# First head's operands written by engines, loads moved ahead, constant matmuls at the start

### What is the reference?

```python
# q, k, v: (2, 8, 768, 64) f32; proj: (64, 6)
q_bits = einsum('bhsd,dk->bhsk', q, proj) > 0        # the same for k
bucket = sum(bits * 2**arange(6), axis=-1)
mask = q_bucket[:, :, :, None] == k_bucket[:, :, None, :]
scores = where(mask, q @ k.T / sqrt(64), -1e9)
attn = softmax(scores)                               # denominator + 1e-9
x = (attn @ v) as (1536, 512)
x = (h * tanh(softplus(h))) @ w_out,  h = x @ w_in   # 512 -> 2048 -> 512
out = (P(h) / Q(h)) @ w_out2,  h = x @ w_in2         # cubic over |quadratic|
```

### What does the change do?

The first head's (pair 0, head 0) six operand parts are copied by engines in place of DMAs: two by ACT, one by DVE, three by POOL. Its code rows go from `code` to `qa` by ACT and, times -BIG, to `ka` by POOL, per half of the columns, so `scale_code(0)` is no longer ahead of them; it now runs after all parts are there, for the second head. SP issues the load of v at the start, then the second head's six copies, then the load of pair two's q and k, then the second head's code. PE runs 16 matmuls on a tile of ones before the first `bit_sums` and 8 between these and the first scores, into a bank (`ps_o`) that is written anew before it is read. The tile of ones lies in `y_f`, unused then.

```diff
@@ -54,6 +54,8 @@
 XL = 2
 SETUP = 7
 DIST = 128
+PARTS_ACT, PARTS_DVE, PARTS_POOL = 4, 1, 5
+WARM = (16, 8)
 
 
 def constant_table():
@@ -91,6 +93,7 @@
         w_raw = sb("w_raw", [P, 2, 2, 512], F32)
         y_f = sb("y_f", [P, KT, HALF], F32)
         w_a = sb("w_a", [P, WRES, 4, 512], F32R)
+        ones = y_f[:, 0, 0:(P + HALF) // 2].bitcast(BF16)
         ab = sb("ab", [P, 8], F32)
         cst = sb("cst", [P, 4], F32)
 
@@ -146,6 +149,8 @@
         spread = [sem("spread_even"), sem("spread_odd")]
         bit_mm = sem("bit_mm")
         code_ok, z_ok = sem("code_ok"), sem("z_ok")
+        part_act, part_dve, part_pool = sem("part_act"), sem("part_dve"), sem("part_pool")
+        warm_ok = sem("warm_ok")
         vh_ok, v_ok = sem("vh_ok"), sem("v_ok")
         s_ok = sem("s_ok")
         mx_ok = sem("mx_ok")
@@ -368,17 +373,16 @@
             sp.dma_start(pj[:].rearrange("p n m -> p (n m)"), proj).then_inc(pj_ld, 16)
             load_qk(0)
             sp.dma_start(tab[:], table).then_inc(tab_ld, 16)
+            load_v(0)
+            sp.sem_inc(spread[0], DIST)
             for n in range(2):
                 sp.wait_ge(qk_hi, n + 1)
                 for part in ((0, 1), (3, 4))[n]:
-                    spread_part(0, part)
+                    spread_part(1, part)
                 sp.wait_ge(qk_lo, n + 1)
-                spread_part(0, (2, 5)[n])
-            load_v(0)
+                spread_part(1, (2, 5)[n])
+            load_qk(1)
             sp.wait_ge(code_ok, 1)
-            spread_code(0)
-            load_qk(1)
-            spread_head(0, 1)
             spread_code(1)
             sp.dma_start(ab[:, 0:4], coef_a.partition_broadcast(P)).then_inc(c_ld, 16)
             sp.dma_start(ab[:, 4:6], coef_b.partition_broadcast(P)).then_inc(c_ld, 16)
@@ -431,7 +435,11 @@
 
             def scores(i, s, t):
                 h = 2 * i + s
-                if t == 0:
+                if first(i, s) and t == 0:
+                    pe.wait_ge(part_act, PARTS_ACT)
+                    pe.wait_ge(part_dve, PARTS_DVE)
+                    pe.wait_ge(part_pool, PARTS_POOL)
+                elif t == 0:
                     pe.wait_ge(spread[s], DIST * i + DIST)
                 if not (first(i, s) and t < 2):
                     pe.wait_ge(mx_ok, h * QT + t - 1)
@@ -478,11 +486,18 @@
                 if part == 2:
                     z.then_inc(pv_ok, 1)
 
+            def warm_up(count):
+                for m in range(count):
+                    mm(ps_o[:, 0:HALF], ones[:, 0:P], ones[:, P:P + HALF], start=True, stop=True)
+
             def prologue():
+                pe.wait_ge(warm_ok, 1)
+                warm_up(WARM[0])
                 pe.wait_ge(c_dve, SETUP)
                 for n in range(2):
                     for half, bank in enumerate((ps_r, ps_t[:, 0, :])):
                         bit_sums(0, half, n, bank)
+                warm_up(WARM[1])
                 for t in range(3):
                     scores(0, 0, t)
 
@@ -643,6 +658,14 @@
                 for n, (hi, raw) in enumerate(((q_hi, q_raw), (k_hi, k_raw))):
                     act.wait_ge((q_ld, k_ld)[n], 16)
                     fn(hi[:], raw[:], ACT.Copy, scale=-SCALE if n == 0 else 1.0).then_inc(qk_hi, 1)
+                act.wait_ge(qk_hi, 2)
+                fn(ka[0:D, 0, :], k_hi[0:D, :].bitcast(F32), ACT.Copy).then_inc(part_act, 1)
+                fn(qb[0:D, 0, :], q_hi[0:D, :].bitcast(F32), ACT.Copy).then_inc(part_act, 1)
+                act.wait_ge(z_ok, 2)
+                for half in range(2):
+                    act.wait_ge(r_ok, half + 1)
+                    fn(qa[D:D + ROWS, 0, half_cols[half]], code[0:ROWS, half_cols[half]].bitcast(F32),
+                       ACT.Copy).then_inc(part_act, 1)
                 exp(0, 0, 0)
                 exp(0, 0, 1)
 
@@ -826,6 +849,7 @@
                 tt(y_f[:, 2 + c, :], x_f[:, c, :], bank[:, 0:HALF], ALU.mult).then_inc(r_ok, 1)
 
             def prologue():
+                nc.vector.memset(ones, 1.0).then_inc(warm_ok, 1)
                 nc.vector.memset(cst[:, 0:1], 2.0).then_inc(c_dve, 1)
                 nc.vector.memset(cst[:, 2:3], 1e-9).then_inc(c_dve, 1)
                 nc.vector.memset(cst[:, 1:2], 1.0 + 1e-6).then_inc(c_dve, 1)
@@ -841,6 +865,9 @@
                     dve.wait_ge(qk_hi, n + 1)
                     stt(lo[:], raw[:], -SCALE if n == 0 else 1.0, hi[:].bitcast(F32),
                         ALU.mult, ALU.subtract).then_inc(qk_lo, 1)
+                dve.wait_ge(qk_lo, 2)
+                nc.vector.tensor_scalar(kb[0:D, 0, :], k_lo[0:D, :].bitcast(F32), 1.0, None,
+                                        ALU.mult).then_inc(part_dve, 1)
                 dve.wait_ge(tab_ld, 16)
                 bucket_bits(0, 0)
                 bucket_bits(0, 1, ps_t[:, 0, :])
@@ -981,7 +1008,21 @@
                 pool.sem_inc(xl_ok, XL)
                 nc.gpsimd.memset(qa[D:P, :, :].bitcast(F32), 0.0).then_inc(z_ok, 1)
                 nc.gpsimd.memset(ka[D:P, :, :].bitcast(F32), 0.0).then_inc(z_ok, 1)
+                for n, (dst, src, sent, value) in enumerate(((qa[0:D, 0, :], q_hi, qk_hi, 1), (qb[D:P, 0, :], q_lo, qk_lo, 1),
+                                                             (kb[D:P, 0, :], k_hi, qk_hi, 2))):
+                    pool.wait_ge(sent, value)
+                    if n:
+                        pool.wait_ge(part_pool, n)
+                    ts(dst, src[0:D, :].bitcast(F32), 1.0, 1.0, ALU.mult, ALU.mult).then_inc(part_pool, 1)
                 pool.wait_ge(z_ok, 2)
+                for half in range(2):
+                    pool.wait_ge(r_ok, half + 1)
+                    pool.wait_ge(part_pool, 3 + half)
+                    ts(ka[D:D + ROWS, 0, half_cols[half]], code[32:32 + ROWS, half_cols[half]].bitcast(F32), -BIG, 1.0,
+                       ALU.mult, ALU.mult).then_inc(part_pool, 1)
+                pool.wait_ge(part_act, PARTS_ACT)
+                pool.wait_ge(part_dve, PARTS_DVE)
+                pool.wait_ge(part_pool, PARTS_POOL)
                 scale_code(0)
                 split_v(0, 0)
```

### Where does the old version spend its time?

The page is one execution under the profiler, slowest core; times in us unless marked ns, Lnnn a source line. Parts: engine busy times, 40 slices in busy tenths (PEclk is TensorE's granted clock), DMA queues, the critical chain, the costliest instruction groups (busy, mean ns, idle before and its releaser), DMA issues.

```text
span 816.6 us, 14970 instructions
## 1 busy us (share of the span) xinstructions
PE 776.9 (95%) x4368; PEld 730.6 (89%) x4368; DVE 732.6 (90%) x843; ACT 614.6 (75%) x1257; POOL 616.1 (75%) x575
## 2 busy tenths in 40 slices
PE   4899999999999999999999999998999999999997
PEld 4799999999988988999999999987888999999995
DVE  3688889888886999999799889999999999998996
ACT  2688888888886677766667676787878778777774
POOL 2556686677624999998699879989987777776774
PEclk8899999999999999999999999999999999999999
DMA  7637556565620232000000002222101001001001
GB/s 197 160 83 182 144 123 170 138 147 128 135 60 1 78 104 78 2 1 1 0 0 0 0 1 78 78 78 78 53 1 40 1 1 39 0 0 39 0 0 39
DMA packets 35753, 50.13 MB, mean 61 GB/s; under 512 B 3840, under 2 KB 20480, under 8 KB 35712
## 3 DMA queue, kind: packets, MB, share of 16 engines
q1 hardware_dynamic: 35712, 49.63, 23.5%
HBM read 26.42 MB, written 3.15 MB: 36 GB/s over the span
## 4 chain that ended last, share of the span: by engine, by line
PE 35%; POOL 16%; DVE 11%; issue 3%; ACT 2%; POOLq 0%; DVEq 0%; ACTq 0%
DVE t_d L895 7%; PE bank L540 6%; PE bank L541 6%; PE bank L539 6%; POOL t_u L1017 4%; POOL t_g L1020 4%; POOL g_lo L1037 3%; PE bank L566 3%; PE bank L568 3%; PE bank L567 3%; PE bank L574 3%; PE bank L575 3%; PE bank L576 3%; POOL w_b L1055 2%; DVE t_g L898 2%
## 5 line engine op out<-in xcount | busy, mean ns | idle before, releaser
L1037 POOL TENSOR_TENSOR g_lo<-t_g,g_hi 128x384 fp32r<-128x384 f32 x128 | 131.9, 1031 | 71.7 <-ACT g_hi L719 71.7
L885 DVE RECIPROCAL t_d<-t_d 128x384 f32<-128x384 f32 x64 | 162.6, 2541 | 8.7 <-ACT t_d L698 8.5
L895 DVE RECIPROCAL t_d<-t_d 128x384 f32<-128x384 f32 x64 | 162.3, 2537 | 1.3 <-POOL t_d L1029 1.3
L800 DVE TENSOR_SCALAR_CACHE_REDUCE prob<-ps_s 128x768 f32<-128x768 f32 x96 | 91.7, 955 | 23.9 <-PE ps_s L440 20.4
L719 ACT ACTIVATE g_hi<-t_g 128x384 fp32r<-128x384 f32 x128 | 66.8, 522 | 55.3 <-DVE t_g L898 52.9
L541 PE MATMUL bank<-x_hi,w_b 128*128 (+1 forms) x320 | 108.0, 337 | 0.0
L540 PE MATMUL bank<-x_lo,w_b 128*128 (+1 forms) x320 | 107.9, 337 | 0.0
L539 PE MATMUL bank<-x_hi,w_b 128*128 (+1 forms) x320 | 107.9, 337 | 0.0
L606 ACT ACTIVATE prob<-prob,nmax 128x768 f32<-128x768 f32 x96 | 90.4, 942 | 12.3 <-DVE prob L800 12.3
L811 DVE TENSOR_TENSOR pt_lo<-ps_t,pt_hi 128x384 fp32r<-128x384 f32 x160 | 81.5, 550 | 12.4 <-ACT pt_hi L624 11.7
L624 ACT ACTIVATE pt_hi<-ps_t 128x384 fp32r<-128x384 f32 x160 | 70.0, 491 | 28.7 <-PE ps_t L455 28.3
(11 more groups left out here) (123 smaller groups left out, 2305.5 us busy)
## 6 DMA issues: line engine op xcount, KB each, us to landing
w_raw<-moe_w_in_dram SPq DMA_DIRECT2D x32, 256.0 KB, 2.7
w_raw<-moe_w_out_dram SPq DMA_DIRECT2D x32, 256.0 KB, 2.7
q_raw<-q_dram SPq DMA_DIRECT2D x8, 384.0 KB, 4.2
k_raw<-k_dram SPq DMA_DIRECT2D x8, 384.0 KB, 4.6
qb<-q_hi SPq DMA_DIRECT2D x16, 192.0 KB
qa<-q_hi SPq DMA_DIRECT2D x16, 192.0 KB
qb<-q_lo SPq DMA_DIRECT2D x16, 192.0 KB
kb<-k_hi SPq DMA_DIRECT2D x16, 192.0 KB
```

Source lines behind the costliest of these rows:

```text
L800: nc.vector.tensor_scalar(prob[:, t % 3, :].rearrange("p (o k) -> p o k", o=2), ps_s[:, t % 2, :, 0:HALF], MASKED, FAR, ALU.min, ALU.min, ...
L885: nc.vector.reciprocal(t_d[:, j, :], t_d[:, j, :]).then_inc(rc_ok, 1)
L895: nc.vector.reciprocal(t_d[:, j, :], t_d[:, j, :]).then_inc(rc_ok, 1)
L1037: tt(g_lo[:, f % 4, :], t_g[:, f % 2, :], g_hi[:, f % 4, :].bitcast(F32), ALU.subtract).then_inc(gl_ok, 1)
```

### How fast was the old version?

| | |
|---|---|
| median of 3 runs | 818.8 us (818.66 to 820.35) |
| profiled execution | 818.42 us, span 816.6 us |
| busy share of the span | PE 95%, DVE 90%, ACT 75%, POOL 75% |
| granted TensorE clock, mean | 0.992 |
| DMA, mean over the span | 61 GB/s |

### Did it help?

Change in run time: -1.2%.

| | before | after |
|---|---|---|
| median | 818.73 us (817.13 to 820.35, 4 runs) | 808.65 us (808.23 to 808.98, 4 runs) |
| profiled execution / its span | 818.42 / 816.6 us | 808.23 / 806.4 us |

The ratio is 0.9876, 95% interval 0.9859 to 0.9893: 10.1 us faster. The forecast was 810.3 us.

A forecast was written before the change was run, and what follows sets the result against it. From 33 us PE is busy 26.30 of 27.00 us at full clock, so time saved earlier reaches the end whole. Some 9 us less 0.5 us for new waits gives 818.8 - 8.5 = 810.3 us, range 807.3 to 813.3.

The forecast's parts named there:

- the earlier start: At the first scores: they start near 10.3 us instead of 15.51 us, 5.2 us earlier.
- the clock: In the head after the first scores: mean clock was 0.74; at full clock it should gain another 1 us.
- new waits: Up to the second pair's q_lo: 0.5 us taken off the 9 us gain for new short waits.
- The first wait: Before the first scores: 5.02 us of idle PE goes; bit sums about 2 us sooner, last short copies about 0.5 us.
- The second wait: At the second pair's split: code lands near 16 us, 9 us earlier than 25.09; the 3.27 us stall mostly vanishes.
- The strongest way to the other side: Copies and loads crowd POOL and the DMA queue, split as late as before: about 820.5 us; chance of slower 0.02.
- The constant matmuls: Before bit sums and first scores: they bring full clock; if they do not raise it, near 812.5 us.

### Why was the prediction right?

The change took two waits of PE off the start of the kernel, and with them stretches at the low clock: 818.73 us became 808.65 us. The first was 5.02 us ahead of the first scores, for the DMA of the first head's code rows. The second was 3.27 us for q_lo, the low part of the second pair's q, which POOL's split of that pair could only write once the second head's DMAs had landed (that split writes the buffers they read). Removing one of them alone paid little or nothing, since the other grew: with the engine copies and the constant matmuls but the loads where they were, PE waited 7.01 us for q_lo and the kernel took 816.74 us; with the loads moved but all copies by DMA, it waited 11.39 us ahead of the first scores and the kernel took 820.12 us. At one product of the third head, at 43 us, PE is 10.17 us ahead, and the whole span is 10.2 us shorter. The forecast of 810.3 us was met in its mechanism, but two of its terms missed in opposite directions: the earlier start was put about 1.1 us too large and the clock about 1.8 us too small. That they cancelled in part is luck; the rest of the 1.6 us between forecast and result is about 1 us that the forecast took off for rounding and for new waits.

**The first wait.** Forecast: scores start near 10.3 us, 5.2 us sooner, since the bit sums end about 2 us sooner at full clock and the code rows come from two engines in about 0.5 us. Measured: 11.40 us, 4.11 us sooner. Each copy was as short as thought (0.50 us on POOL, ACT's two 0.98 us together), but POOL's second one waited for its first, and 0.92 us passed from the finished code to the scores. And the code came only 0.67 us sooner, not 2: its second half ran on DVE from 9.88 us against 10.53 before, though the bit sums ran at full pace (0.34 us each instead of 0.52), because q_lo on DVE took 1.61 us instead of 0.96 while POOL copied in the same stretch, and k_hi started at 6.10 us instead of 5.36. With POOL kept from copying until the low parts were written q_lo took 0.96 us again and the scores started at 11.00 us. The Trainium skill says of this, in GPSIMD Engine Reference, Specifications, that POOL shares its SBUF interfaces with DVE and contends with DVE instructions that have two SBUF inputs, as this one has; the run agrees, with 1.61 us beside POOL's copy and 0.96 us without it. That the code rows had to leave the DMA queue was shown by sending them by DMA again, with the six operand parts still on engines: the scores started at 17.33 us and the kernel took 814.91 us.

**The second wait.** Forecast: the second pair's split starts near 16 us, 9 us sooner, because the second head's copies are issued ahead, and the 3.27 us wait of PE for q_lo all but vanishes; otherwise it eats the gain. Measured: 15.85 us, 9.24 us sooner, and no wait in that execution; in a second profile of the same kernel 16.83 us and 0.62 us. This was the step that the forecast hung on, and it held: with the loads put back where they were, the scores started at 10.93 us but PE waited 7.01 us for q_lo, and the kernel took 816.74 us. With the loads moved and all copies still by DMA it took 820.12 us. The strongest way to the other side, a split as late as before, did not come about because the loads had been moved: with them put back the split started at 22.84 us.

**The clock.** Forecast: about 1 us, in the first head. This was the term that was sized too small; it measured 2.79 us. From the first scores to the second pair's bit sums the time fell from 13.14 to 8.30 us, by 4.84 us; less the wait of 3.27 us that leaves 1.57 us. There the score matmuls took 0.52 us each until 21 us in the kernel before, and take 0.34 us now. A further 10.17 - 8.95 = 1.22 us came behind the second wait, where the granted clock had been 0.66 on average from 28 to 33 us and is 1.00 now. The forecast counted the wait but not the slow stretch that follows it, and it gave no working for its 1 us. The rows of the kernel before could have sized the term: 14.02 us of busy PE at a mean clock of 0.74 give some 14.02 x (1 - 0.74) = 3.6 us, an estimate that takes the mean as that of the busy time. With the loads moved and all copies by DMA, PE did not wait for q_lo, and 1.49 us of the ground it had lost by then against the kernel before came back, the price of that slow stretch once more. The sum of the measured terms is 4.11 + 3.27 + 1.57 + 1.22 = 10.17 us. The terms of the forecast add up to 5.2 + 3.27 + 1 = 9.5 us; it rounded this down to about 9 us without saying why, and took off 0.5 us for new waits, which left 8.5 us.

**The constant matmuls.** The forecast took them as the reason for the full clock, with 2.2 us more if they failed. They are a small part of it. Without them the changed kernel took 809.40 and 810.14 us, 0.6 to 1.5 us more than with them; alone in the kernel before they gave a ratio of 0.9997 (0.9984 to 1.0010). They raise the pace of the bit sums, from 0.52 to 0.34 us each, and the short gap behind these keeps it up. With them in the kernel before, the bit sums ran at 0.34 us, but after 5.03 us of idle PE the first score matmul took 0.69 us. Without them in the changed kernel it hung on whether the pace had risen before the gap: in one profile it had, by the last three bit sums, and the first score matmul took 0.41 us after 1.65 us of idle PE; in the other it had not, and the first score matmul took 0.66 us after 1.39 us. The Trainium skill, TensorE: Matmul & The Clock Gate, Part 1 (the HAM clock gate), says that the number of slow matmuls at a kernel's start varies from run to run; these two profiles of one kernel agree, with 9 and 21 matmuls before the pace rose.

What stays open is whether a further 1 us can be had at this start. With POOL's copies held back, the second pair's split waiting for the six copies alone, and v loaded later, the kernel took 807.67 us (807.49 to 808.02), against 808.65 and 808.85 us of the changed kernel, and PE did not wait for the split. The ratios of these to the kernel before overlap.

### What carries over to other kernels?

When a first wait is removed, look for the next thing that came from the same queue: here the engine writes and constant matmuls with the loads left in place kept about 2 of 10 us, and the moved loads without the engine writes lost 1.4 us. A small DMA can be late by what was issued ahead of it (here 36 KB took from 1.55 to 3.84 us), so operands that an idle engine can copy in half a microsecond should not go behind megabytes of others. Price an idle stretch of PE with the slow stretch that follows it, and leave constant matmuls for the last step, after the gap itself is short.

### What was not expected of the hardware?

- A copy of 64 x 768 f32 on POOL beside DVE's scalar_tensor_tensor on 128 x 768 f32 lengthened the latter from 0.96 to 1.61 us. Without POOL's copy it was 0.96 us again. In the two profiles of the kernel after, the one that started second took longer in these overlaps: where DVE's k_lo began at 7.13 us and POOL's copy at 7.29 us (second profile of the kernel after), DVE took 0.94 us and POOL 1.48 us instead of 0.83.
- Issuing the code's DMA 1.07 us sooner did not make its receiver start sooner (15.69 against 15.51 us). From the end of its issue to the start of the scores the same 36 KB took 1.55 us in the kernel before, 2.80 us there, and 3.84 us behind the second head's copies and the load of pair two.
- After 5.03 us of idle PE the granted clock was 0.50 for some 5 us, although the bit sums had run at full pace until just before (the kernel before with the constant matmuls alone). There, 2.41 us of idle PE ahead of the second pair's bit sums were also followed by slow matmuls (0.69, then 0.53 us); after 1.65 us of idle time, in one profile without the constant matmuls, the first scores ran at full pace.
- At the very start the clock column is no guide: from 6 to 11 us the kernel before is given as 1.00, while a bit-sum matmul of 384 columns took 0.52 us against 0.34 in the kernel after. The durations were used there.
